# Second layer's down projection as seven products of block sums

**Profiler page.** How to read it: one execution, slowest core, us unless ns; L and a number is a source line. 1 busy time by engine, 2 the same in 40 slices (tenths; PEclk the granted TensorE clock), 3 DMA queues, 4 the chain that set the end, 5 groups by cost and what they waited for, 6 DMA issues and landing times.

```text
span 628.7 us, 10327 instructions
## 1 busy us (share of the span) xinstructions
PE 622.0 (99%) x3085; PEld 521.2 (83%) x3085; DVE 307.7 (49%) x747; ACT 311.1 (49%) x564; POOL 306.5 (49%) x251
## 2 busy tenths in 40 slices
PE   8999999999999999999999999999999999999997
PEld 6888888888888888877888888888888888888886
DVE  8768766655877666553333342233433322333333
ACT  5665555554655555553444454444544444544443
POOL 7236555554565555634444444444444444444442
PEclk9999999999999999999999999999999999999999
DMA  7878443222222221012332300000010000100001
GB/s 179 217 239 256 139 135 101 76 75 80 73 68 69 67 67 43 1 34 102 100 100 100 102 4 1 0 0 0 4 65 1 0 0 0 67 0 0 0 0 67
DMA packets 20035, 41.38 MB, mean 66 GB/s; under 512 B 3040, under 2 KB 9312, under 8 KB 20000
## 3 DMA queue, kind: packets, MB, share of 16 engines
q1 hardware_dynamic: 19424, 40.75, 21.9%
q10 hardware_dynamic: 576, 0.20, 0.2%
HBM read 37.80 MB, written 3.15 MB: 65 GB/s over the span
## 4 chain that ended last, share of the span: by engine, by line
PE 96%; DVE 2%; issue 1%; ACT 0%; POOL 0%; DVEq 0%; ACTq 0%; POOLq 0%
PE ps_y L549 14%; PE ps_h L516 14%; PE ps_y L541 14%; PE ps_y L543 14%; PE ps_h L521 14%; PE ps_h L526 14%; PE ps_b L490 4%; PE ps_b L474 2%; PE ps_y L490 1%; PE ps_s L465 1%; PE ps_s L463 1%; PE ps_h L501 1%; PE ps_s L449 1%; DVE work L910 1%; PE ps_y L556 1%
## 5 line engine op out<-in xcount | busy, mean ns | idle before, releaser
L1224 POOL TENSOR_TENSOR wout_lo<-w_raw,wout_hi 128x512 fp32r<-128x512 f32 x96 | 124.9, 1301 | 190.6 <-ACT wout_hi L827 190.6
L1129 DVE TENSOR_SCALAR g_hi<-square,gate 128x512 fp32r<-128x512 f32 x96 | 68.9, 718 | 281.1 <-ACT square L861 281.1
L541 PE MATMUL ps_y<-g_hi,wout_hi 128*128 128x512 f32 x384 | 150.2, 391 | 0.0
L543 PE MATMUL ps_y<-g_hi,wout_lo 128*128 128x512 f32 x384 | 149.6, 390 | 0.0
L1218 POOL TENSOR_TENSOR win_lo<-w_raw,win_hi 128x512 fp32r<-128x512 f32 x96 | 125.2, 1304 | 18.2 <-ACT win_hi L741 13.5
L855 ACT ACTIVATE relu<-ps_h 128x512 f32<-128x512 f32 x96 | 57.5, 599 | 117.7 <-PE ps_h L526 116.6
L827 ACT CAST wout_hi<-w_raw 128x512 fp32r (+1 forms) x96 | 59.7, 621 | 109.4 <-PE ps_y L549 106.5
L549 PE MATMUL ps_y<-g_lo,wout_hi 128*128 128x512 f32 x384 | 106.4, 398 | 0.9 <-DVE g_lo L1136 0.9
L516 PE MATMUL ps_h<-x_hi,win_hi 128*128 128x512 f32 (+1 forms) x380 | 104.9, 398 | 0.0
L521 PE MATMUL ps_h<-x_lo,win_hi 128*128 128x512 f32 (+1 forms) x380 | 102.0, 390 | 0.0
L526 PE MATMUL ps_h<-x_hi,win_lo 128*128 128x512 f32 (+1 forms) x380 | 101.9, 390 | 0.0
(11 more groups left out here) (107 smaller groups left out, 483.3 us busy)
## 6 DMA issues: line engine op xcount, KB each, us to landing
w_raw<-w_in SPq DMA_DIRECT2D x32, 512.0 KB, 3.6
qk_raw<-qk_in SPq DMA_DIRECT2D x67, 192.0 KB, 3.3
values<-v_in SPq DMA_DIRECT2D x40, 132.0 KB, 2.1
out<-tables SPq DMA_DIRECT2D x8, 256.0 KB, 2.6
out<-work SPq DMA_DIRECT2D x4, 256.0 KB, 2.1
w_raw<-qk_in SPq DMA_DIRECT2D x4, 192.0 KB, 4.6
qk_raw<-qk_in SPq DMA_DIRECT2D x4, 128.0 KB, 3.6
w_raw<-qk_in SPq DMA_DIRECT2D x4, 128.0 KB, 3.1
```

The costliest lines, as they stand in the source:

```text
L541: nc.tensor.matmul(ps_y[:, k, 0:n], wout_hi[:, j % 2, k * P:(k + 1) * P], g, start=bank_read is not None, stop=False)
L543: nc.tensor.matmul(ps_y[:, k, 0:n], wout_lo[:, j % 2, k * P:(k + 1) * P], g, start=False, stop=False)
L1129: nc.vector.tensor_scalar(g_hi[:, j % 2, 0:size], squares, s_gate, b_gate, ALU.mult, ALU.add).then_inc(g_hi_done, 1)
L1224: nc.gpsimd.tensor_tensor(wout_lo[:, j % 2], raw[:, CT:], wout_hi[:, j % 2], ALU.subtract).then_inc(wout_lo_done, 1)
```

**Starting point.**

- median of 3 runs: 630.53 us (630.5 to 630.53)
- the profiled execution: its time, its span: 630.53 us, 628.7 us
- TensorE matmuls (PE): busy 622.0 us, 99% of the span, 3085 instructions
- TensorE weight loads (PEld): 521.2 us, 83%, 3085
- VectorE (DVE): 307.7 us, 49%, 747
- ScalarE (ACT): 311.1 us, 49%, 564
- GpSimd (POOL): 306.5 us, 49%, 251
- granted TensorE clock: 0.999 of full
- chain that ended last: PE 96%, DVE 2%, issue 1%

**Reference program.**

```python
def _moe_ref(x, w_in, w_out, s, b):
    r = np.maximum(x @ w_in, 0.0)              # w_in 512 x 2048
    return (s * (r * r) + b) @ w_out           # w_out 2048 x 512

def _moe2_ref(x, w_in, w_out):
    r = np.maximum(x @ w_in, 0.0)
    return (r * r) @ w_out

x = _attn_ref(q, k, v, n_global, n_local)      # windowed attention, as (1536, 512)
x = _moe_ref(x=x, **moe)
return _moe2_ref(x=x, **moe2)
```

**Change tried.** In the second layer, chunks are taken in pairs. The weights of a pair of chunks (2 x 128 features by 512 outputs) are seen as a 2 x 2 matrix of blocks (chunk, half of the outputs) with A11, A12, A21, A22, the squared features as a 2 x 2 matrix of blocks (chunk, half of 256 tokens) with B11, B12, B21, B22. Sums and differences of blocks are made in float32 on VectorE (S1 to S4 of the weights, T1 to T4 of the features), and each of the 14 operands is split into high and low part. Seven products of blocks, each of 2 x 128 outputs by 256 tokens and of three matmuls for each 128 outputs, are added up over the eight pairs of a round in seven PSUM banks; at the round's end seven additions on VectorE and a copy on ScalarE make the four blocks of the output from them. The first matmul of each bank in a round runs over 512 columns, half of them zeros. The products of a pair are made one pair later, three behind one up product and four behind the next. The up products alone stay as they were, but all in one bank of `ps_h` save the first. Multiplication by the gate 1 and the addition of 0 are gone from the second layer. Buffers of the attention give their room to the new ones; the three rounds are no longer a loop.

```diff
+        A11, A12, A22, S1, S2, S3, S4 = range(NPARTS)
+        B11, T1, B22, B21, T3, T2, T4 = range(NPARTS)
+        PRODUCTS = {1: (A11, B11), 2: (A12, B21), 3: (S4, B22), 4: (A22, T4), 5: (S1, T1), 6: (S2, T2), 7: (S3, T3)}
+        FIRST_HALF, SECOND_HALF = (1, 2, 6), (5, 7, 3, 4)
...
+        m_bank = {1: ps_s, 2: ps_b, 6: ps_y[:, 0], 5: ps_y[:, 1], 7: ps_y[:, 2], 3: ps_y[:, 3], 4: ps_h[:, 1]}
...
         @block.tensor
...
+            def product(m, t, slot, u=None, closes=False):
+                w, x = PRODUCTS[m]
+                pe.wait_ge(ww_hi_done, 3 * t + 3)
+                pe.wait_ge(ww_lo_done, 3 * t + 3)
+                cast = 1 if x <= T1 else 2 if x <= B21 else 3
+                pe.wait_ge(gw_hi_done, 3 * t + cast)
+                pe.wait_ge(gw_lo_done, 3 * t + cast)
...
+                g_hi_part, g_lo_part = part(gw_hi[slot], x), part(gw_lo[slot], x)
+                for c in range(2):
+                    o = m_bank[m][:, c * HT:(c + 1) * HT]
+                    columns = slice(w * HT + c * P, w * HT + (c + 1) * P)
+                    if u is not None and c == 0:
+                        nc.tensor.matmul(m_bank[m], ww_hi[slot][:, columns], with_zeros(x), start=True, stop=False)
+                    else:
+                        nc.tensor.matmul(o, ww_hi[slot][:, columns], g_hi_part, start=False, stop=False)
+                    nc.tensor.matmul(o, ww_lo[slot][:, columns], g_hi_part, start=False, stop=False)
+                    last = nc.tensor.matmul(o, ww_hi[slot][:, columns], g_lo_part, start=False, stop=closes and c == 1)
+                last.then_inc(m_done, 1)
+
+            def period(u, g, q):
...
+                up(u, s, g, 2 * q, bank=1 if opened else 0, relus=s - 1 if opening else s - 2 if opened else s)
+                if opening:
+                    down_hi(s - 1, 3, CT)
+                    down_lo(s - 1, 3, CT, True)
+                else:
+                    for m in FIRST_HALF:
+                        product(m, t - 1, 1 - q, starts, closes)
+                up(u, s + 1, g, 2 * q + 1, bank=0, relus=s if opened else s + 1)
+                if not opening:
+                    for m in SECOND_HALF:
+                        product(m, t - 1, 1 - q, starts, closes)
...
         @block.scalar
...
+            def period(u, g, q):
...
+                if not opening:
+                    act.wait_ge(g_sums_done, 4 * t)
+                    cast_features(t - 1, 1 - q, T3, T4)
+                split_next_win_hi(u, g, 2 * q, s)
+                act.wait_ge(w_sums_done, 4 * t + 4)
+                wait(act, m_done, 7 * (t - 1))
+                cast_weights(q, S1, S4, w_sums)
+                wait(act, g_sums_done, 4 * t - 2)
+                squares(s, 2 * q, 1 if opened else 0, stage[:, 0:CT])
+                if opening:
+                    for k in range(KC):
+                        split_y_hi(u, s + 1, k)
+                act.wait_ge(g_sums_done, 4 * t + 1)
+                cast_features(t, q, B11, T1)
+                if follows_round(u, g) and q == 0:
+                    copy_m1(u - 1, t - 1)
+                split_next_win_hi(u, g, 2 * q + 1, s + 1)
+                cast_weights(q, A11, A11, raw_weights(f)[:, CT:CT + HT])
+                cast_weights(q, A12, A22, raw_weights(f + 1)[:, CT:])
...
+                squares(s + 1, 2 * q + 1, 0, staged(B22, B21))
+                act.wait_ge(square_done, s + 2)
+                cast_features(t, q, B22, B21)
...
         @block.vector
...
+            def period(u, g, q):
...
+                if not opening:
+                    split_features_lo(t - 1, 1 - q, B22, B21, 2)
+                    split_features_lo(t - 1, 1 - q, T3, T4, 3)
+                if follows_round(u, g) and q == 1:
+                    finish_outputs(u - 1, t - 2)
+                dve.wait_ge(square_done, s + 1)
+                vec.tensor_tensor(staged(T1), part(stage, 0), staged(B11), ALU.subtract).then_inc(g_sums_done, 1)
+                wait(dve, m_done, 7 * (t - 1))
+                split_features_lo(t, q, B11, T1, 1)
+                if follows_round(u, g) and q == 0:
+                    begin_outputs(u - 1, t - 1)
...
+                sum_weights(t + 1, *after_pair(g, q))
+                dve.wait_ge(square_done, s + 2)
+                vec.tensor_tensor(staged(T3), staged(B22), part(stage, 0), ALU.subtract).then_inc(g_sums_done, 1)
+                vec.tensor_tensor(staged(T2), staged(B22), staged(T1), ALU.subtract).then_inc(g_sums_done, 1)
+                dve.wait_ge(g_sums_done, 4 * t + 3)
+                vec.tensor_tensor(staged(T4), staged(T2), staged(B21), ALU.subtract).then_inc(g_sums_done, 1)
...
         @block.gpsimd
...
+            def period(u, g, q):
...
+                split_win_lo(s + 1, 1, f + 1)
+                split_part_lo(t, q, S1, S4, w_sums, 1)
+                g_next, q_next = after_pair(g, q)
+                split_win_lo(s + 2, 0, 4 * g_next + 2 * q_next)
+                split_part_lo(t, q, A11, A11, raw_weights(f)[:, CT:CT + HT], 2)
+                split_part_lo(t, q, A12, A22, raw_weights(f + 1)[:, CT:], 3)
```

More of the change, by code:

```diff
@@ L75, in block_mixed_stack @@
         relu = sb("relu", [P, CT])
[L76 to L79, removed]
-        gate = sb("gate", [P, 4])
[L82 to L89, removed]
+        stage = sb("stage", [P, 4 * CT])
+        x_rows = stage[:, 0:DM]
+        square = stage[:, CT:3 * CT].rearrange("p (j n) -> p j n", n=CT)
+        g_f32 = stage[:, 3 * CT:4 * CT]
+        g_parts = sb("g_parts", [P, 4 * CT], F32R)
+        g_hi, g_lo = (g_parts[:, a:a + 2 * CT].rearrange("p (j n) -> p j n", n=CT) for a in (0, 2 * CT))
+        gate = sb("gate", [P, 4])
         ident = sb("ident", [P, P])
         zeros = sb("zeros", [P, CT], mybir.dt.bfloat16)
-        tables = sb("tables", [P, 2 * KC * CT])
         nmax = sb("nmax", [P, 2, 2])
@@ L100, in block_mixed_stack @@
         flag = sb("flag", [P, 1], I32)
+        tile_start = sb("tile_start", [P, NT])
+        tile_start_now = sb("tile_start_now", [P, 1])
+        neg_slope = sb("neg_slope", [P, H])
+        neg_slope_now = sb("neg_slope_now", [P, 1])
+        qk_raw = attention_sb("qk_raw", [P, 4, QC + KCOL])
+        qk_parts = attention_sb("qk_parts", [P, 2 * (QC + 2 * KCOL)], F32R)
+        values = attention_sb("values", [P, 2 * HP, VC])
+        work = attention_sb("work", [P, 2, 2, 2 * WIN])
+        probs_t = attention_sb("probs_t", [P, 2, 4 * P])
+        tables = attention_sb("tables", [P, 2 * KC * CT])
+        qk_hi = qk_parts[:, 0:2 * (QC + KCOL)].rearrange("p (j n) -> p j n", j=2)
+        k_lo = qk_parts[:, 2 * (QC + KCOL):].rearrange("p (j n) -> p j n", j=2)
+        scores, probs = work[:, 0], work[:, 1]
+        attention_scope.close()
         bias_all = tables[:, 0:H * WIN].rearrange("p (h n) -> p h n", n=WIN)
@@ L122, in block_mixed_stack, with part, with_zeros, staged @@
         all_dist, all_keep, all_fill, all_global, all_rel = (tables[:, a * S:(a + 1) * S] for a in range(5))
[L123 to L127, removed]
+        all_scores, all_probs, all_rel0 = (flat(t, 0, S) for t in (scores, probs, square))
+        HT = CT // 2
+        NPARTS = 7
+        PAIRS = FC // 2
+        part_size = NPARTS * HT
+        A11, A12, A22, S1, S2, S3, S4 = range(NPARTS)
+        B11, T1, B22, B21, T3, T2, T4 = range(NPARTS)
+        PRODUCTS = {1: (A11, B11), 2: (A12, B21), 3: (S4, B22), 4: (A22, T4), 5: (S1, T1), 6: (S2, T2), 7: (S3, T3)}
+        FIRST_HALF, SECOND_HALF = (1, 2, 6), (5, 7, 3, 4)
+        MADE = {m: n for n, m in enumerate(FIRST_HALF + SECOND_HALF, 1)}
+        gw_hi = (sb("gw_hi0", [P, part_size + HT], F32R), sb("gw_hi1", [P, part_size], F32R))
+        gw_lo = [sb(f"gw_lo{j}", [P, part_size], F32R) for j in range(2)]
+        ww_hi = (sb("ww_hi0", [P, part_size], F32R), g_parts)
+        ww_lo = (sb("ww_lo0", [P, part_size], F32R), wout_parts)
+        w_sums = sb("w_sums", [P, 4 * HT])[:]
+        y_blocks = sb("y_blocks", [P, KC, CT])
+        m1_copy = sb("m1_copy", [P, CT])[:]
+        def part(t, first, last=None):
+            return t[:, first * HT:((first if last is None else last) + 1) * HT]
+        def with_zeros(x):
+            return gw_hi[0].rearrange("p (a n) -> p a n", n=HT)[:, x::NPARTS - x]
+        def staged(first, last=None):
+            return part(stage, first + 1, first + 1 if last is None else last + 1)
         ps_y = psum("ps_y", [P, KC, CT])
@@ L230, in rounds_after_general, with second_layer, pair_of, is_opening @@
                 groups(eng, step, u, 1, NG)
[L232 to L238, removed]
+        def second_layer(eng, period):
+            for u in range(L2, NROUNDS):
+                for q in range(2):
+                    period(u, 0, q)
+                with eng.Fori(1, NG) as g:
+                    for q in range(2):
+                        period(u, g, q)
+        def pair_of(u, g, q):
+            return PAIRS * (u - L2) + 2 * g + q
+        def is_opening(u, g, q):
```

(110 more changed lines are left out.)

60 lines of the change are left out of this document (53 added, 7 removed).

**Predicted.** TensorE was taken to bound the kernel where the change acts; -9.6 us for shorter products, +2.2 for widened matmuls, +1.5 at the start and +1.3 at the end sum to -4.6, or 626 us, range 621.5 to 638.

**Outcome.** The kernel now needs 7.5% more time.

| | before | after |
|---|---|---|
| median | 630.52 us (4 runs) | 677.98 us (677.73 to 678.83, 4 runs) |
| ratio | | 1.0755, 95% interval 1.0736 to 1.0774 |
| span of the profiled execution | 628.7 us | 675.9 us |
| PE, matmuls | 3085 | 3517 |
| DVE busy | 307.7 us | 457.1 us |

A forecast was written before the change was run, and what follows sets the result against it.

The forecast's parts named there:

- the widened matmuls: Opening the banks in the second layer: 21 matmuls widened by 256 columns, 0.107 us each, +2.2 us.
- TensorE's share: Second-layer down half: 42 short matmuls cost 5.04 us a pair instead of 5.44, taking away 9.6 us over 24 pairs.
- The step that failed: Second-layer pairs: ScalarE's 7.7 us, VectorE's 5.5 and GpSimd's 7.2 fit a 10.5 us period.
- the longest chain: From up product through square, sums, cast and low part: about 2 us of slack, nearly vanishing only at round ends.
- TensorE's instruction issue: Block products' waits: 0.08 us lost on each of 168 products, 13 us, about 640 us; chance of slower overall 0.32.
- The opening: Pipeline's start: four casts of the old banks stand before the first block cast, +1.5 us.
- the longer end: Behind the last products: three chained additions of 0.69 us and a short wait for the last sums, +1.3 us.

The follow-up runs named there:

- the improved kernel: Kernel after, with all low parts on VectorE except the layer's first (GpSimd), the opening's waits, casts and products reordered, and one round-end addition earlier: 628.16 us, ratio 0.996.

**Why the prediction was wrong.**

The forecast was 626 us, 4.6 less than before; measured were 678, 47.5 more.

**Main cause.** In the second layer, VectorE's new sums and low parts read two inputs from SBUF, and such an instruction does not run beside GpSimd's instructions, which make the weights' low parts. VectorE's sum T1, for one, took 2.11 us instead of 0.42. The stretched instructions and VectorE's waits for ScalarE's casts and squares follow one another in VectorE's order, and TensorE waited at the end of that chain for the features' low parts. Over the 21 pairs of chunks from the third on a pair took 12.28 us instead of 10.55 (the forecast's 10.48 and the widened matmuls), which makes 36 of the 52 us between forecast and measurement. With all low parts moved from GpSimd to VectorE, which makes 1024 columns in 1.22 us instead of 2.40, a pair took 10.47 us in quiet stretches and the kernel 634.2. With GpSimd's low parts of the down weights cut to 32 columns in the last two rounds and VectorE's work kept, a pair there took 10.45 and the kernel 646.6.

**TensorE's share was right.** Forecast were 42 matmuls at 0.12 us in place of 24 at 0.227, 10.48 us a pair with the up products. They started 0.12 us apart, and wherever the other engines kept up the pair took 10.45 to 10.47.

**The step that failed** is that the other engines' work fits a 10.5 us period, with 7.7 us on ScalarE, 5.5 on VectorE and 7.2 on GpSimd, and that the longest chain through them keeps about 2 us of slack. The sizes were about right (7.2, and 5.7 and 7.0 estimated from instructions that met nothing), but each engine was held against the period by itself. VectorE and GpSimd exclude each other for most of this work, and one after the other it comes to about 12.7 us. The slack went with it: in the pair looked at, TensorE waited 0.82 and 0.31 us for low parts of the features. The profile before could have warned. In its first layer a VectorE instruction (line 1129) that takes 0.55 us in the second layer took 1.33, because it began at 150.45 us while an instruction of GpSimd ran until 151.50. The features' low part (line 1136), 0.69 us in the second layer, took 1.65 at 175.46 us, beside an instruction of GpSimd that ran from 175.10 to 176.56. The timeline of the kernel before for the first of the two:

```profile
150.21 1.29 POOL L1218 TENSOR_TENSOR win_lo<-w_raw,win_hi 128x512 fp32r<-128x512 f32 x1
150.45 1.33 DVE L1129 TENSOR_SCALAR g_hi<-square,gate 128x512 fp32r<-128x512 f32 x1 [2.60 <-ACT square L861]
```

Line 1136 has two SBUF inputs; line 1129 has only one tensor input (the squares; the gate is two numbers for each partition) and waited all the same; why is not shown. So the number of inputs alone does not say which VectorE instructions collide.

Moving GpSimd's 1024 column instruction behind the sum T1, where it had stretched that sum from 0.42 to 2.11 us, did not help: the next low part took 2.46 us instead of 0.69, and a pair took 12.56. So the loss is not that of a single unlucky meeting. "SBUF — State Buffer" in the Trainium skill says under "Summary: rules for kernel authors" that, where VectorE has two SBUF inputs and GpSimd reads SBUF, the one that issues second waits until the first has finished; T1, which began 0.57 us into GpSimd's instruction of 1024 columns and ended 0.28 us after it, agrees. With one of T1's two inputs in PSUM it took 0.42 us inside GpSimd's instruction, and the kernel 657.9 us.

**The other side was named wrongly.** The strongest way to slower was said to be TensorE's instruction issue, at 640 us. Leaving a third of the block matmuls out left a pair at 12.38 us and the kernel at 675.4, and with all of them in place TensorE went without idle time, from 406 to 606 us, once GpSimd's low parts were made on VectorE. Issue cost nothing that was seen in these pairs. Nor did TensorE wait for GpSimd directly: from 400 to 640 us every wait of its matmuls ended with a low part from VectorE or a cast from ScalarE.

**The opening was mis-sized.** The opening is the stretch in which the second layer starts while the first layer's last down products are made; its four casts ahead of the first block cast were put at 1.5 us beyond the plain work. From the end of the first layer's last step (361.2 us) to the start of the third pair (392.21) went 31.0 us, where the plain sum is 19.4 (8.2 for three up or down products, 10.5 for a pair, 0.75 for widened matmuls): 11.6. In it are the wait for a small cast of zeros before the first up product (3.60 us), waits for low parts, and matmul groups of four that took 1.5 to 1.9 us between starts where others took 0.9. The granted clock was 0.52 from 364 to 371 us, after TensorE had idled for 3.60 us, and 0.66 from 384 to 389, after idle times of 2.13 and 0.30 us. Moving only the wait for zeros gave 2.6 us back.

**The sum of the difference.** Of the 52 us between forecast and measurement about 10 are in the opening (11.6 less 1.5) and 36 in the next 21 pairs (12.28 instead of 10.55, each). The 6 us that remain lie in the last pair and the end; no run prices these two apart.

**The small gain existed.** With the low parts on VectorE and the opening reordered the kernel took 628.2 us, 0.4% less than before. Of the 7.4 us that by the forecast the pairs gain after the widened matmuls, the opening, which still lasts 22.7 us instead of 19.4, and the longer end take most.

What stays open is how a pair's 12.28 us are made up. The estimate of 12.7 us is too high as a sum, since an instruction's duration overlaps the next one's start (sums of 0.41 us begin 0.33 us apart), and the two engines do not fill the pair: both idle for 1.08 us of it. With T1's second input taken from PSUM the sum left 12.3 us a pair, and 11.43 were measured on average, although TensorE then also waited for T1. So the sum of the two engines' work tells that they will not fit, and not how long a pair takes. The other open end is the start of the layer: in the improved kernel ScalarE's and VectorE's first instructions come after 2.9 and 2.5 us of idle time that ends with "issue". ScalarE has the same 2.9 us in the kernel before, where TensorE did not wait for it. What causes it was not tried.

**What to carry to other kernels.**

Before giving VectorE more work, ask where each instruction's inputs lie: those with two SBUF inputs, and those that a profile shows stretched beside GpSimd, are to be added to GpSimd's busy time, and the sum held against the period. If the sum is too long, consider moving GpSimd's elementwise work to VectorE, which did the same columns here in about half the time (1.22 us instead of 2.40) and had nothing left to collide with once all of it was moved. A saving of a few per cent on the bounding engine is worth only what the fill of a new pipeline leaves of it, so price the first and last pair as carefully as the steady one.

**What the runs showed of the hardware.**

- A VectorE subtraction of 256 float32 columns with both inputs in SBUF took 0.41 to 0.43 us alone, 2.10 to 2.13 us in 21 of 24 pairs where it began inside a GpSimd instruction of 1024 columns (2.40 us), and 0.42 us in the same place with one input in PSUM.
- A VectorE instruction with one tensor input in SBUF (512 columns, float32 to float32r, two numbers for each partition) took 0.55 us alone and 1.33 us where it began 0.24 us into a GpSimd instruction.
- For one subtraction of 1024 columns with a float32r result, VectorE needed 1.22 us, GpSimd 2.40.
- Float32r matmuls of 128 rows by 256 columns, each with new weights, kept 0.12 us between starts for 24 in a row, with waits on semaphores among them.
- After 3.6 us of idleness at the layer's start TensorE's groups of four 512-column matmuls took 1.88 and 1.70 us from start to start instead of 0.91, at a granted clock of 0.52 from 364 to 371 us: the lower of its two levels (1.2 GHz instead of 2.4).
